# Low-weight products of the up projections: two output tiles on 64 rows each

### What does this kernel compute?

```python
out = np.einsum('hk,bskhg->bshg', w, x_unf)          # w: softmax of weight, 8 heads, 7 taps
x = out.reshape(8192, 192)
h = x @ moe_w_in;  x = np.maximum(0.01 * h, h) @ moe_w_out
h = x @ moe2_w_in
P = a[0] + a[1] * h + a[2] * h**2 + a[3] * h**3
Q = 1.0 + abs(b[0]) * abs(h) + abs(b[1]) * h**2
out = (P / (Q + 1e-06)) @ moe2_w_out
```

### What does the change do?

In `up`, a pair's two output tiles each had five products of 128 rows; the fifth multiplied `wa[m][:, 3]` with the third slice of `xs[m]`, over both its halves. Now each tile has four such products and one over 64 rows that takes only the high part of the rest: the first tile's on partitions 0 to 63, the second tile's on 64 to 127, issued one behind the other. The low part of the rest is no longer multiplied with this weight slice. Since the high part lies on one half of the partitions, ScalarE copies it to the other half into a new tile `xs_again`, once for each layer and block. With `low_first`, which `up_1` gets in plain steps with n > 0, the two products come ahead of the other eight, right behind the last two of `up_2`. The scratch tile `fold` goes, and its uses move into `out_cm`.

```diff
@@ -96,7 +96,8 @@
         zero_halo = sb("zero_halo", [HALO, D])
         conv_sb = spare[1][0:CT, 0:CTILES * D].rearrange("p (t d) -> p t d", t=CTILES)
         out_cm = sb("out_cm", [P, 2, COLS])
-        fold = sb("fold", [P, COLS])
+        xs_again = sb("xs_again", [P, COLS], F32R)
+        x2_rest = out_cm[DR:P, 1, :]
         out_tok = sb("out_tok", [P, SUB // 2, 2 * D])
         eye = sb("eye", [P, P])
         eye2 = sb("eye2", [P, DR])
@@ -110,10 +111,10 @@
         coef_a = sb("coef_a", [P, 4])
         coef_b = sb("coef_b", [P, 2])
         one = sb("one", [P, 1])
-        inside = fold[0:CROWS, 0:CYC * K]
-        diagonal = fold[0:CROWS, P:P + 2 * K - 1 + K * CYC + K]
+        inside = out_cm[0:CROWS, 0, 0:CYC * K]
+        diagonal = out_cm[0:CROWS, 1, 0:2 * K - 1 + K * CYC + K]
         diagonals = bass.AP(diagonal.tensor, diagonal.offset,
-                            [[COLS, CROWS], [1, 2 * K - 1], [K, CYC + 2]])
+                            [[2 * COLS, CROWS], [1, 2 * K - 1], [K, CYC + 2]])
         same_all = same[:, :]
         same_tap = bass.AP(same_all.tensor, same_all.offset, [[2 * K - 1, CROWS], [0, HEADS], [1, K], [1, K]])
...
@@ -189,6 +190,8 @@
         s_xt = sem("xt_in_psum")
         s_xt_hi = sem("xt_hi")
         s_xt_lo = sem("xt_lo")
+        s_xt_again = sem("xt_hi_rest_on_lower_rows")
+        s_x2_again = sem("x2_hi_rest_on_upper_rows")
         s_h1 = sem("h1_in_psum")
         s_h2 = sem("h2_in_psum")
...
@@ -518,6 +521,8 @@
                 act.wait_ge(s_acc1, STEPS * c + STEPS)
                 wait(act, s_h2, STEPS * c)
                 nc.scalar.activation(xs[1][:, 0:3:2, :], acc[0][:, :, :], ACT.Copy).then_inc(s_x2_hi, 1)
+                act.wait_ge(s_x2_hi, c + 1)
+                nc.scalar.activation(xs_again[DR:P, :], xs[1][0:DR, 2, :].bitcast(F32), ACT.Copy).then_inc(s_x2_again, 1)
 
             def out_copies(c):
                 act.wait_ge(s_ot, c + 1)
@@ -602,6 +607,8 @@
                 nc.scalar.activation(xs[0][:, 0, :], front_ps(c)[:, 0, ::-1], ACT.Copy).then_inc(s_xt_hi, 1)
                 act.wait_ge(s_xt, c + 1)
                 nc.scalar.activation(xs[0][DR:P, 2, :], front_ps(c)[DR:P, 1, ::-1], ACT.Copy).then_inc(s_xt_hi, 1)
+                act.wait_ge(s_xt_hi, 2 * c + 2)
+                nc.scalar.activation(xs_again[0:DR, :], xs[0][DR:P, 2, :].bitcast(F32), ACT.Copy).then_inc(s_xt_again, 1)
 
             split_hi_part(0, 0)
@@ -717,10 +724,11 @@
                 dve.wait_ge(s_x2_hi, c + 1)
                 V.tensor_tensor(xs[1][:, 1, :], acc[0][:, 0, :], xs[1][:, 0, :].bitcast(F32),
                                 ALU.subtract).then_inc(s_x2_lo, 1)
-                V.tensor_tensor(fold[DR:P, :], acc[0][0:DR, 1, :], xs[1][0:DR, 2, :].bitcast(F32),
+                wait(dve, s_ot, c - 1)
+                V.tensor_tensor(x2_rest, acc[0][0:DR, 1, :], xs[1][0:DR, 2, :].bitcast(F32),
                                 ALU.subtract).then_inc(s_x2_low, 1)
                 dve.wait_ge(s_x2_low, c + 1)
-                V.tensor_tensor(xs[1][DR:P, 2, :], acc[0][DR:P, 1, :], fold[DR:P, :], ALU.add).then_inc(s_x2_lo, 1)
+                V.tensor_tensor(xs[1][DR:P, 2, :], acc[0][DR:P, 1, :], x2_rest, ALU.add).then_inc(s_x2_lo, 1)
 
             def quotient_hi(n):
@@ -897,6 +905,8 @@
                 if j == 3:
                     pe.wait_ge(s_xt_hi, 2 * c + 2)
                     pe.wait_ge(s_xt_lo, 2 * c + 2)
+                if j == 4:
+                    pe.wait_ge(s_xt_again, c + 1)
 
             def x2_ready(n, j):
                 c = n // STEPS
@@ -906,26 +916,44 @@
                     pe.wait_ge(s_x2_lo, 2 * c + 1)
                 if n % STEPS == 0 and j == 3:
                     pe.wait_ge(s_x2_lo, 2 * c + 2)
-
-            def up(m, pair0, dst, ready, done):
+                if n % STEPS == 0 and j == 4:
+                    pe.wait_ge(s_x2_again, c + 1)
+
+            def up(m, pair0, dst, ready, done, low_first=False):
 
                 def term(half, j):
                     f = 2 * (pair0 % STEPS) + half
-                    w = [wa[m][:, i, f * P:(f + 1) * P] for i in range(4)]
-                    lhs, part = ((w[0], 0), (w[1], 0), (w[0], 1), (w[2], 2), (w[3], 2))[j]
-                    return T.matmul(dst[:, half, :], lhs, xs[m][:, part, :], start=(j == 0), stop=(j == 4))
-
+                    w = [wa[m][:, i, f * P:(f + 1) * P] for i in range(3)]
+                    lhs, part = ((w[0], 0), (w[1], 0), (w[0], 1), (w[2], 2))[j]
+                    return T.matmul(dst[:, half, :], lhs, xs[m][:, part, :], start=(j == 0 and not low_first),
+                                    stop=(j == 3 and low_first))
+
+                def low_weights():
+
+                    ready(4)
+                    for half in range(2):
+                        f = 2 * (pair0 % STEPS) + half
+                        here = slice(half * DR, (half + 1) * DR)
+                        x_hi = xs[m][here, 2, :] if half != m else xs_again[here, :]
+                        last = T.matmul(dst[:, half, :], wa[m][here, 3, f * P:(f + 1) * P], x_hi,
+                                        start=low_first, stop=not low_first)
+                    return last
+
+                if low_first:
+                    low_weights()
                 if pair0 == 0 or (m == 0 and pair0 == STEPS):
-                    for j in range(5):
+                    for j in range(4):
                         ready(j)
                         for half in range(2):
                             last = term(half, j)
                 else:
                     for half in range(2):
-                        for j in range(5):
+                        for j in range(4):
                             if half == 0:
                                 ready(j)
                             last = term(half, j)
+                if not low_first:
+                    last = low_weights()
                 last.then_inc(done, 1)
 
             def down_high(m, pair0, hi):
@@ -1013,7 +1041,7 @@
                         pe.wait_ge(s_lo2, n - LAG2 + 1)
                         down_low(1, k0, lo2[k], s_acc2)
 
-                def up_1():
+                def up_1(low_first=False):
                     if runs(m0, PAIRS):
                         if m0 == STEPS // 4:
                             pe.wait_ge(s_wlo, lo_done(2))
@@ -1026,7 +1054,8 @@
                             pe.wait_ge(s_ot_copy, o0 + 1)
                         hidden_1_free()
 
-                        up(0, m0, hidden_1(n), lambda j: xt_ready(m0 // STEPS, j) if transposes else None, s_h1)
+                        up(0, m0, hidden_1(n), lambda j: xt_ready(m0 // STEPS, j) if transposes else None, s_h1,
+                           low_first)
 
                 def down_1(lag):
                     k0 = m0 - lag
@@ -1053,7 +1082,7 @@
                         down_1(LAG1 + 1)
                     up_1()
                 else:
-                    up_1()
+                    up_1(n > 0)
                     down_2()
                     if alone:
```

### What does the profiler show before the change?

The page is one execution under the profiler, slowest core; times in us unless marked ns, Lnnn a source line. Parts: engine busy times, 40 slices in busy tenths (PEclk is TensorE's granted clock), DMA queues, the critical chain, the costliest instruction groups (busy, mean ns, idle before and its releaser), DMA issues.

```text
span 1260.0 us, 15048 instructions
## 1 busy us (share of the span) xinstructions
PE 1240.5 (98%) x5856; PEld 1031.4 (82%) x5856; DVE 1039.0 (82%) x911; ACT 1042.8 (83%) x1026; POOL 612.7 (49%) x270
## 2 busy tenths in 40 slices
PE   8999999999999999999999999999999999999987
PEld 7888888888888888888888888888888888878866
DVE  6678888887887888878788888878878888787898
ACT  6788888888888888888888888888888888888886
POOL 0054554455455445444545544554554454455575
PEclk9999999999999999999999999999999999999989
DMA  9200000000000000000000000000000000000000
GB/s 212 64 14 1 21 7 1 26 1 27 1 1 27 1 26 2 1 26 1 27 1 18 10 1 26 1 27 1 1 27 1 27 1 1 14 1 14 1 1 25
DMA packets 24147, 21.37 MB, mean 17 GB/s; under 512 B 1715, under 2 KB 22797, under 8 KB 24077
## 3 DMA queue, kind: packets, MB, share of 16 engines
q1 hardware_dynamic: 23933, 20.32, 6.0%
q10 hardware_dynamic: 144, 0.10, 0.0%
HBM read 14.12 MB, written 6.29 MB: 16 GB/s over the span
## 4 chain that ended last, share of the span: by engine, by line
PE 94%; DVE 4%; ACT 1%; issue 1%; DMA 1%; SPq 0%; DVEq 0%
PE h L916 44%; PE acc L938 9%; PE acc L939 9%; PE acc L945 9%; PE acc L955 9%; PE acc L956 9%; PE h L858 2%; PE h L874 1%; DVE hi L730 1%; PE h L886 1%; PE acc L916 1%; PE h L885 1%; DMA pol<-in_moe_w_in 1%; DVE den L736 0%; DVE den L742 0%
## 5 line engine op out<-in xcount | busy, mean ns | idle before, releaser
L916 PE MATMUL h<-xs,wa 128*128 128x512 f32 x2520 | 602.2, 390 | 5.0 <-DVE pol L742 2.2
L410 POOL TENSOR_TENSOR den<-den,rec 128x1024 f32<-128x1024 f32 x123 | 297.1, 2416 | 626.2 <-DVE den L742 413.7
L916 PEld LDWEIGHTS h<-xs,wa 128*128 128x128 f32 x2520 | 471.3, 188 | 107.9 <-DVE pol L750 4.9
L415 POOL TENSOR_TENSOR lo<-den,rec 128x1024 fp32r<-128x1024 f32 x122 | 294.8, 2417 | 0.0
L730 DVE SCALAR_TENSOR_TENSOR hi<-pol,coef_a,rec 128x1024 fp32r<-128x1024 f32 x118 | 151.5, 1284 | 117.2 <-issue 75.4
L938 PE MATMUL acc<-hi,wb 128*128 128x512 f32 x496 | 197.3, 398 | 1.6 <-DVE hi L730 1.6
L955 PE MATMUL acc<-lo,wb 128*128 128x512 f32 x496 | 193.4, 390 | 0.7 <-POOL lo L415 0.7
L939 PE MATMUL acc<-hi,wb 128*128 128x512 f32 x496 | 193.3, 390 | 0.0
L956 PE MATMUL acc<-lo,wb 128*128 128x512 f32 x496 | 193.1, 389 | 0.0
L491 ACT ACTIVATE rec<-h 128x1024 f32<-128x1024 f32 x123 | 126.4, 1027 | 75.8 <-PE h L916 75.8
L756 DVE TENSOR_TENSOR lo<-h,hi 128x1024 fp32r<-128x1024 f32 x127 | 155.0, 1220 | 35.7 <-ACT hi L552 34.4
(11 more groups left out here) (136 smaller groups left out, 1017.8 us busy)
## 6 DMA issues: line engine op xcount, KB each, us to landing
out<-out_tok SPq DMA_DIRECT2D x15, 384.0 KB, 2.8
spare<-in_x SPq DMA_DIRECT2D x16, 247.5 KB
rec<-in_moe_w_out SPq DMA_DIRECT2D x4, 384.0 KB, 10.4
spare<-in_x SPq DMA_DIRECT2D x16, 82.5 KB
spare<-in_x SPq DMA_DIRECT2D x16, 78.0 KB
pol<-in_moe_w_out SPq DMA_DIRECT2D x3, 384.0 KB, 9.8
den<-in_moe_w_in SPq DMA_DIRECT2D x2, 512.0 KB, 10.5
rec<-in_moe_w_in SPq DMA_DIRECT2D x4, 256.0 KB, 9.9
```

The source lines that it names most:

```text
L410: nc.gpsimd.tensor_tensor(den_of(n)[:, :], den_of(n)[:, :], rec_of(n)[:, :], ALU.mult).then_inc(s_den, 1)
L415: nc.gpsimd.tensor_tensor(lo2[n % 2][:, :], den_of(n)[:, :], rec_of(n)[:, :], ALU.mult).then_inc(s_lo2, 1)
L916: return T.matmul(dst[:, half, :], lhs, xs[m][:, part, :], start=(j == 0), stop=(j == 4))
```

### How fast was the old version?

| | us | share |
|---|---|---|
| time, median of 3 runs | 1262.85 | |
| span of the profiled execution | 1260.0 | |
| TensorE matmul busy | 1240.5 | 98% |
| TensorE weight load busy | 1031.4 | 82% |
| VectorE busy | 1039.0 | 82% |
| ScalarE busy | 1042.8 | 83% |
| GpSimd busy | 612.7 | 49% |
| chain of work that ended last: TensorE | | 94% |

### What did the forecast say?

TensorE, busy 98%, was taken to bound the kernel where the change acts. Saving 58 us and paying 36 us for changes of form left 22 us saved: 1241 us, 8 times in 10 between 1210 and 1290.

### What happened to the run time?

Run time went up by 1.1%.

The changed kernel took 1275.86 us (1275.70 to 1279.11, 4 runs) beside 1263.43 us for the kernel before: a ratio of 1.0113, with a 95% interval of 1.0089 to 1.0136. It is slower by about 12 us between the medians.

The account below looks back on a forecast made before the run.

Parts of the forecast that it names:

- 58 us saved: Up projections on TensorE: each of 256 layer pairs runs two low-weight products at once, saving 0.2265 us, 58.0 us in all.
- 362 changes at 0.10 us: TensorE switching between full-row and half-row products around 181 groups: 0.10 us a change assumed, 36 us in all.
- that one term: The assumed price of one change between full-row and half-row products on TensorE, 0.10 us of a 0.16 us overlap.
- the way to the other side: Rival at TensorE's form changes: weights cannot load during the drain either; 87 us cost, about 1292 us; slower given 0.29.
- 0.16 us: Overlap of neighbouring TensorE products, lost if a change empties the array; over all changes 59 us, which cancels the saving.
- my two cases: Price of a TensorE form change: 0.10 us, ending at 1241 us, or 0.16 plus some 0.08 us, ending at about 1292.
- the copies beside the path: On ScalarE, 32 new copies, each smaller than a 1.03 us split, were taken to stand beside the path.
- busy shares of 82 and 83%: VectorE and ScalarE, busy 82 and 83%, were taken to fit a step shortened by a few per cent.

### Why the kernel became slower where I forecast a gain

**The main cause is the price of a change between full-row and half-row products: 0.20 us measured, 0.10 us in my sum.** I reckoned 58 us saved by running the two low-weight products of a pair at once, less 362 changes at 0.10 us, 36 us, so a gain of 22 us, to 1241 us. At 0.20 us the changes cost 72 us, and the sum is a loss of 14 us. With the form alone, without its copies, the kernel was 13.8 us slower (1273.79 against 1260.02 us); with them the changed kernel took 1275.86 us, about 16 us more than the runs of the kernel before at the same granted clock. The saving was sized right: with both products put on the same 64 rows, so that they cannot overlap, the kernel took 57.1 us more.

**The step that failed is the size of that one term.** I took 0.10 us for the engine running empty, a figure that no row gave, and held the weight load for hidden. On entering a group the trace shows about 0.09 us in which nothing new starts and then about 0.10 us of a weight load that is no longer pulled ahead: the load's row has 0.35 us of idle time ahead of it, and it starts together with its own product at 610.17 us. I had named this load as the way to the other side and given it 0.08 us on top of 0.16 us. The load was there, the stop ahead of it was shorter than 0.16 us, and the sum lay between my two cases, inside my range of 1210 to 1290 us but on the losing side. The split into 0.09 and 0.10 us is read from records whose ends are modelled; only their sum was tested, by more changes: 150 further ones, with as many half-row products as before, cost 31.2 us, 0.21 us each.

**It amounts to a rule of group size.** Two changes cost 0.40 to 0.44 us. Two products run at once save 0.2265 us, so a group standing alone loses about 0.2; four products of two layers save 0.453 us, so a double group comes out even: 4.52 us against 4.53 for the up projections of a plain step. Six single groups a block make the loss. With half rows only in four double groups a block, and the copies at a later place, the kernel took 1259.89 us beside 1260.16.

The Trainium skill, TensorEngine Tiling (Array Packing), Key Properties, says that changing the mode drains the engine. The trace agrees that the change stops the engine, with 0.20 us a change. Whether the array is empty by then cannot be read from it, since the ends of matmuls are modelled. The page gives no duration and says nothing of the load.

**I had the copies beside the path, and they are on it.** ScalarE is busy 83% of the time, yet the copy of 0.63 us in the phase that transposes the input delays the polynomial, and the next up projection waits for that polynomial with only 0.32 us to spare. With full rows in the changed order and the copies, the kernel took 1271.73 us; without the copies, 1259.98 us. In the changed kernel they add only about 2 us: TensorE comes late to that projection anyway and starts it just 0.03 us after the work ahead of it.

**I let TensorE's saving pass to the end in full, which it would not have done.** I argued from busy shares of 82 and 83% that the other engines fit a shorter step. With one of ten products of each pair and layer left out, which is 58 us of TensorE, and no copies, the kernel gained 17 us; with two left out, 30 us of 116. VectorE, GpSimd and ScalarE form a loop from one quotient to the next that goes round in 8.79 us. Five of a block's eight steps took just that before the change, and they took the same with one and with two products left out; only the three steps with more work became shorter. TensorE's plain step was 9.06 us, so it could shrink by 0.27 us before the loop set the pace, and the full saving was 0.45 us. So even a free change of form, by the measure of nine products, would have ended near 1243 us rather than 1205.

### What carries over to other kernels?

Products on half the rows, side by side, save a slot for each pair but pay at both borders of the group: set the number of slots that a group saves against the two changes, and use full rows where it saves only one. Before a gain on the busiest engine is put into a sum, leave that much of its work out in one run, because busy shares of the others hide a loop that binds a few per cent below; the spacing of one instruction of that loop, step by step, shows it before any change. A small new instruction on an engine with idle time is free only at a place where nobody waits for what stands behind it, and its place can decide its whole cost: with the copies at the end of ScalarE's step, and one group a block fewer on half rows, the kernel took 1259.89 us instead of 1270.21.

### What did the runs show of the hardware?

The two half-row products of a pair started within 0.01 us of each other (610.17 and 610.18) and took one slot together: with both put on the same rows, the kernel took 57.1 us more, where one slot for each of 256 pairs is 58.0. The Trainium skill, TensorE: Matmul & The Clock Gate, Part 3: Packing small matmuls — row/col tiling, has products on different row groups start about 4 ns apart, and shows it for tiles of 32 rows. The trace, told to 0.01 us, fits that for 64 rows. I had not expected the weight load of the first product behind a change, in either direction, to start only together with its own product, after the turn of the product ahead: 0.35 us idle ahead of it on entry, 0.36 us on leaving, against 0.03 to 0.04 us between loads of the same form. The whole price was 0.20 to 0.21 us a change at 22 and at 32 changes a block, so it did not depend on how closely the groups stood in these kernels.
